# Weighing all four pairs of an attention tile in one block, in a mixed attention and feed-forward kernel

**Profile.** The page is one execution under the profiler, slowest core; times in us unless marked ns, Lnnn a source line. Parts: engine busy times, 40 slices in busy tenths (PEclk is TensorE's granted clock), DMA queues, the critical chain, the costliest instruction groups (busy, mean ns, idle before and its releaser), DMA issues.

```text
span 607.5 us, 11655 instructions
## 1 busy us (share of the span) xinstructions
PE 599.7 (99%) x3485; PEld 515.8 (85%) x3485; DVE 440.4 (72%) x946; ACT 381.6 (63%) x778; POOL 294.4 (48%) x227
## 2 busy tenths in 40 slices
PE   8999999999999999999999999999999999999997
PEld 6887888888888888888888899989898989989895
DVE  8768788788878887764764667667876668876664
ACT  5766666666766666654455378565776656765663
POOL 7236655556565556645654444525344342535341
PEclk9999999999999999999999999999999999999999
DMA  7956755223333221013223300000010000100001
GB/s 173 229 176 211 206 141 139 70 80 90 80 84 88 70 70 45 0 52 126 78 98 105 104 1 2 0 1 1 1 71 1 0 2 1 69 2 1 0 0 69
DMA packets 20046, 41.51 MB, mean 68 GB/s; under 512 B 3040, under 2 KB 9312, under 8 KB 20000
## 3 DMA queue, kind: packets, MB, share of 16 engines
q1 hardware_dynamic: 19424, 40.75, 23.1%
q10 hardware_dynamic: 576, 0.20, 0.2%
HBM read 37.80 MB, written 3.15 MB: 67 GB/s over the span
## 4 chain that ended last, share of the span: by engine, by line
PE 94%; DVE 3%; issue 1%; ACT 1%; DVEq 0%; ACTq 0%
PE ps_y L676 14%; PE ps_y L668 14%; PE ps_y L670 14%; PE ps_h L640 7%; PE ps_h L648 7%; PE ps_h L653 7%; PE ps_h L873 4%; PE ps_h L872 4%; PE ps_h L871 4%; PE ps_b L585 3%; PE ps_b L576 2%; PE ps_s L873 2%; PE ps_s L872 2%; PE ps_s L871 2%; PE ps_y L612 1%; PE ps_s L565 1%
## 5 line engine op out<-in xcount | busy, mean ns | idle before, releaser
L668 PE MATMUL ps_y<-g_hi,wout_hi 128*128 128x512 f32 x384 | 150.1, 391 | 0.1
L670 PE MATMUL ps_y<-g_hi,wout_lo 128*128 128x512 f32 x384 | 149.9, 390 | 0.0
L676 PE MATMUL ps_y<-g_lo,wout_hi 128*128 128x512 f32 x384 | 106.1, 397 | 0.0
L1458 DVE TENSOR_SCALAR g_hi<-square,gate 128x512 fp32r<-128x512 f32 x48 | 50.5, 1053 | 63.1 <-ACT square L1039 63.1
L1627 POOL TENSOR_TENSOR k_lo<-qk_raw,qk_hi 128x512 fp32r<-128x512 f32 x31 | 45.9, 1482 | 89.7 <-DVE qk_hi L1164 89.7
L1645 POOL TENSOR_TENSOR wout_lo<-w_raw,wout_hi 128x512 fp32r<-128x512 f32 x48 | 64.5, 1343 | 46.2 <-ACT wout_hi L1013 46.2
L668 PEld LDWEIGHTS ps_y<-g_hi,wout_hi 128*128 128x128 f32 x384 | 72.2, 188 | 15.3 <-issue 0.8
L670 PEld LDWEIGHTS ps_y<-g_hi,wout_lo 128*128 128x128 f32 x384 | 72.2, 188 | 14.2
L676 PEld LDWEIGHTS ps_y<-g_lo,wout_hi 128*128 128x128 f32 x384 | 69.9, 188 | 12.9
L1639 POOL TENSOR_TENSOR win_parts<-w_raw,win_parts 128x512 fp32r<-128x512 f32 x48 | 66.0, 1376 | 15.8 <-ACT win_parts L910 13.5
L1093 ACT ACTIVATE relu<-h_sums 128x512 f32<-128x512 f32 x48 | 30.4, 633 | 59.7 <-DVE h_sums L1523 57.5
(11 more groups left out here) (191 smaller groups left out, 1459.8 us busy)
## 6 DMA issues: line engine op xcount, KB each, us to landing
w_raw<-w_in SPq DMA_DIRECT2D x32, 512.0 KB, 3.9
qk_raw<-qk_in SPq DMA_DIRECT2D x67, 192.0 KB, 3.4
values<-v_in SPq DMA_DIRECT2D x40, 132.0 KB, 2.9
out<-staged SPq DMA_DIRECT2D x12, 256.0 KB, 2.3
w_raw<-qk_in SPq DMA_DIRECT2D x4, 192.0 KB, 5.8
qk_raw<-qk_in SPq DMA_DIRECT2D x4, 128.0 KB, 3.5
w_raw<-qk_in SPq DMA_DIRECT2D x4, 128.0 KB, 2.9
values<-v_in SPq DMA_DIRECT2D x6, 66.0 KB, 2.5
```

What stands on the lines that cost most here:

```text
L668: nc.tensor.matmul(ps_y[:, k, 0:n], wout_hi[:, j % 2, k * P:(k + 1) * P], g, start=bank_read is not None, stop=False)
L670: nc.tensor.matmul(ps_y[:, k, 0:n], wout_lo[:, j % 2, k * P:(k + 1) * P], g, start=False, stop=False)
L676: nc.tensor.matmul(ps_y[:, k, 0:n], wout_hi[:, j % 2, k * P:(k + 1) * P], g_lo[:, j % 2, 0:n], start=False, stop=stop).then_inc(down_done, 1)
L1458: nc.vector.tensor_scalar(g_hi[:, j % 2, 0:size], squares, s_gate, b_gate, ALU.mult, ALU.add).then_inc(g_hi_done, 1)
```

**Starting point.**

- time, median of 3 runs: 609.31 us (609.3 to 609.45)
- profiled execution, its own time: 609.36 us
- its span: 607.5 us
- PE, PEld busy: 599.7 us (99%), 515.8 us (85%)
- DVE, ACT, POOL busy: 440.4 us (72%), 381.6 us (63%), 294.4 us (48%)
- chain that ended last: PE 94%, DVE 3%, issue 1%, ACT 1%
- granted TensorE clock: 0.9 or more of full speed in all 40 slices

**Computes.**

```python
def _attn_ref(q, k, v, n_global, n_local):
    scores = scale * np.matmul(q, k.transpose(0, 1, 3, 2)) + bias[None]
    scores = np.where(keep, scores, -1000000000.0)
    scores = scores - np.max(scores, axis=-1, keepdims=True)
    a = np.exp(scores)
    a = a / (np.sum(a, axis=-1, keepdims=True) + 1e-09)
    return np.matmul(a, v).astype(np.float32)

x = attn_out.transpose(0, 2, 1, 3).reshape(B * S, H * D)
h = x @ w_in;  g = s * np.maximum(h, 0.0) ** 2 + b;  x = g @ w_out      # layer 1
h = x @ w_in2; g = np.maximum(h, 0.0) ** 2;          out = g @ w_out2   # layer 2
```

**Patch.** Behind the lead, the four pairs of a tile are weighed in one block of 32 instructions in the first step of the next tile, where before two were weighed in its third step and two in the next tile's first. The results fill all of `ps_b` (128x512), and one ScalarE and one VectorE split of that size take the place of two of 128x256. The transposed probabilities of the third and fourth pair are kept in a free part of `values`. Only the first step's transposes now wait for a split; the others wait for the copy of the transposes before. The loads of values are issued ahead of the next tile's queries and keys, a tile ahead of their use, and in the first round some weight loads no longer stand behind a load of values.

```diff
--- before.py
+++ after.py
@@ -346,7 +346,7 @@

             new = attention and u < L2 - 1 and not (u == 0 and is_first(g) and j == 0)
-            pending = new and j % 2 == 0 or (attention and u == L2 - 1 and is_first(g) and j == 0)
+            pending = (new or attention and u == L2 - 1 and is_first(g)) and j == 0
             return new, pending, pending and is_first(g) and j == 0

         def is_last_pair(u, g, j):
@@ -363,16 +363,14 @@

         def out_of_head(bank, j, h):
-            return bank[h * D:(h + 1) * D, (j % 2) * P:(j % 2 + 1) * P]
-
-        def couples(tile, j):
-            return 2 * (tile - LEAD) + j // 2
-
-        def couple_part(x, tile, j):
-            return xt_part(x, tile - 1 if j == 0 else tile)[:, (j - 2) % HP:(j - 2) % HP + 2]
-
-        def couple_out(bank):
-            return bank[:, 0:2 * P].rearrange("p (k n) -> p k n", n=P)
+            return bank[h * D:(h + 1) * D, j * P:(j + 1) * P]
+
+        def tile_out(bank):
+            return bank.rearrange("p (k n) -> p k n", n=P)
+
+
+        def turned(j):
+            return probs_t[:, j] if j < 2 else flat(values[:, HP:], (j - 2) * 4 * P, 4 * P)

@@ -412,9 +410,9 @@

         @block.sync
         def _(sp):
-            def load_values(n, j, after_lead):
-
-                wait(sp, pv_ready, n - 2 * HP + 1 if after_lead else n - 3)
+            def load_values(n, j):
+
+                wait(sp, pv_ready, n - 2 * HP + 1 if isinstance(n, int) and n < LED + HP else n - 3)
                 sp.dma_start(values[:, j], v_in[bass.ds(n, 1)].rearrange("o p n -> (o p) n")).then_inc(v_loaded[j], 16)

             def load_led(n):
@@ -429,7 +427,7 @@
                 wait(sp, pv_ready, n - 2 * HP + 1)
                 columns = VC if n >= SP_PAIRS else VC // 2
                 sp.dma_start(led_values(n)[:, 0:columns], v_in[n, :, 0:columns]
-                             ).then_inc(led_v_loaded[place(n)], 16)
+                             ).then_inc(v_loaded[0] if n == LED else led_v_loaded[place(n)], 16)

             def load_pair(n, j, before_split):

@@ -442,7 +440,6 @@
                 for rows in (slice(0, D), slice(D, P)):
                     sp.dma_start(qk_raw[rows, j], qk_in[pair].rearrange("o p n -> (o p) n")
                                  ).then_inc(qk_loaded[j], 16)
-                load_values(n, j, before_split and n < LED + HP)

             def load_weights(layer, g, j):

@@ -467,6 +464,7 @@
                 sp.dma_start(gate[:, 0:2], sb_in).then_inc(gate_loaded, 16)
                 for n in range(LED + 1, LED + HP):
                     load_pair(n, n % 4, True)
+                    load_values(n, n % 4)
                     load_weights(0, 0, n - LED - 1)
                 load_weights(0, 0, 3)
                 load_pair(LED + HP, 0, True)
@@ -477,11 +475,17 @@
                     load_pair(LED + HP + j, j, False)
                     load_weights(0, 2, j)
                 for j in range(4):
+                    load_values(LED + HP + j, j)
+                for j in range(4):
                     load_pair(LED + 2 * HP + j, j, False)
                     load_weights(0, 3, j)
                 with sp.Fori(LEAD + 3, NT) as tile:
                     for j in range(4):
+                        load_values(HP * (tile - 1) + j, j)
+                    for j in range(4):
                         load_pair(HP * tile + j, j, False)
+                for j in range(4):
+                    load_values(HP * (NT - 1) + j, j)
             with sp.Else():

                 for n in range(AHEAD):
@@ -583,7 +587,7 @@
                     for h in range(2):
                         first = 2 * seg * VB + VB - D + h * D
                         last = nc.tensor.matmul(out_of_head(bank, j, h), v[:, first:first + D],
-                                                probs_t[:, j % 2, (2 * seg + h) * P:(2 * seg + h + 1) * P],
+                                                turned(j)[:, (2 * seg + h) * P:(2 * seg + h + 1) * P],
                                                 start=(seg == 0), stop=(seg == 1))
                 last.then_inc(pv_ready, 1)

@@ -630,7 +634,7 @@
                 if opens:

                     if attention:
-                        pe.wait_ge(xp_hi_done, HP * NG * u // 2)
+                        pe.wait_ge(xp_hi_done, NG * u)
                     else:
                         pe.wait_ge(xt_hi_done, (tokens[0] + tokens[1]) // P)

@@ -641,7 +645,7 @@
                                      start=(k == 0), stop=False)
                 if opens:
                     if attention:
-                        pe.wait_ge(xp_lo_done, HP * NG * u // 2)
+                        pe.wait_ge(xp_lo_done, NG * u)
                     else:
                         pe.wait_ge(xt_lo_done, (tokens[0] + tokens[1]) // P)
                 for k in range(KC):
@@ -807,21 +811,16 @@
                     score_products(n, j, ps_s)
                 if pending:
                     pe.wait_ge(pt_copied, n)
-                    for ago in (2, 1):
-                        c = (j - ago) % HP
-                        if isinstance(n, int) and n - ago == LED:
-                            pe.wait_ge(led_v_loaded[place(LED)], 16 * (LED // PLACES + 1))
-                            weigh_scaled(c, ps_b, led_values(LED))
-                        else:
-                            pe.wait_ge(v_loaded[c], 16 * (tile - LEAD + (1 if j and c else 0)))
-                            weigh_scaled(c, ps_b, values[:, c])
+                    for c in range(HP):
+                        pe.wait_ge(v_loaded[c], 16 * (tile - LEAD))
+                        weigh_scaled(c, ps_b, values[:, c])

                 def turn():
                     if new:
-                        if j % 2:
+                        if j or is_first(g) and u == 0:
                             pe.wait_ge(pt_copied, n)
                         else:
-                            pe.wait_ge(xp_lo_done, couples(tile, j))
+                            pe.wait_ge(xp_lo_done, tile - LEAD)
                         transpose_scaled(n, j, ps_b)

                 if boundary:
@@ -943,6 +942,12 @@
                     nc.scalar.activation(probs[:, j % 2, h * WIN:h * WIN + keys], scores[:, j % 2, h * WIN:h * WIN + keys],
                                          ACT.Exp, bias=nmax[:, j % 2, h:h + 1], scale=-1.0).then_inc(probs_ready, 1)

+            def copy_turned(n, j, bank):
+                act.wait_ge(pt_ready, n + 1)
+
+                act.wait_ge(pv_ready, max(n - HP + 1, LED) if isinstance(n, int) else n - HP + 1)
+                nc.scalar.copy(turned(j), bank).then_inc(pt_copied, 1)
+
             def copy_pt(n, j, bank, columns=4 * P):
                 act.wait_ge(pt_ready, n + 1)

@@ -954,9 +959,9 @@
                 nc.scalar.copy(xt_part(x_hi, tile), bank.rearrange("p (k n) -> p k n", n=P)
                                ).then_inc(xt_hi_done, 1)

-            def split_couple_hi(n, tile, j, bank):
+            def split_tile_hi(n, tile, bank):
                 act.wait_ge(pv_ready, n)
-                nc.scalar.copy(couple_part(x_hi, tile, j), couple_out(bank)).then_inc(xp_hi_done, 1)
+                nc.scalar.copy(xt_part(x_hi, tile), tile_out(bank)).then_inc(xp_hi_done, 1)

             def lead():
                 t_bank, s_bank = (ps_b, ps_y[:, 1]), (ps_s, ps_y[:, 0])
@@ -1013,7 +1018,7 @@
                 nc.scalar.copy(wout_hi[:, j % 2], raw_weights(4 * g + j)[:, CT:]).then_inc(wout_hi_done, 1)
                 new, pending, boundary = pair_work(u, g, j, attention)
                 if pending:
-                    split_couple_hi(n, tile, j, ps_b)
+                    split_tile_hi(n, tile - 1, ps_b)
                 if new:
                     exponentials_to_scale(n, j, ps_s)
                 if is_first(g) and j == 1 and not attention and u:
@@ -1028,7 +1033,7 @@
                     for k in range(KC):
                         split_y_hi(u, s + 1, k)
                     if new:
-                        copy_pt(n, j, ps_b)
+                        copy_turned(n, j, ps_b)
                 act.wait_ge(h_ready, s + 1)

                 wait(act, square_done, s)
@@ -1209,10 +1214,10 @@
                     nc.vector.tensor_scalar(probs[:, j % 2, h * WIN:(h + 1) * WIN], bank[:, h * WIN:(h + 1) * WIN],
                                             inverse[:, h:h + 1], None, ALU.mult).then_inc(probs_scaled, 1)

-            def split_couple_lo(tile, j, bank):
-                dve.wait_ge(xp_hi_done, couples(tile, j))
-                nc.vector.tensor_tensor(couple_part(x_lo, tile, j), couple_out(bank), couple_part(x_hi, tile, j),
-                                        ALU.subtract).then_inc(xp_lo_done, 1)
+            def split_tile_lo(tile, bank):
+                dve.wait_ge(xp_hi_done, tile - LEAD + 1)
+                nc.vector.tensor_tensor(xt_part(x_lo, tile), tile_out(bank), xt_part(x_hi, tile), ALU.subtract
+                                        ).then_inc(xp_lo_done, 1)

```

(2 more changed lines are left out.)

**Effect.** The edit hardly moved the run time (-0.13%).

| | before | after |
|---|---|---|
| time, median | 609.41 us (609.27 to 609.63, 20 runs) | 608.62 us (608.4 to 608.83, 20 runs) |
| ratio | | 0.9987 (95%: 0.9981 to 0.9993) |
| span of the profiled execution | 607.5 us | 607.0 us |

The change is worth 0.79 us, faster by 0.13%; 2.5 us was forecast (609.3 to 606.8). Three lines of the page of the kernel after: the span, TensorE's busy time, and the chain that ended last by engine.

What follows compares the result with a forecast made beforehand. TensorE, busy 99% of the span, was taken to bound the attention rounds. 609.3 - 3.3 (eight fewer interruptions) + 0.5 (round boundary) = 606.5, stated as 606.8 us because part of the 0.41 us may belong to each matmul; range 606.0 to 608.3.

Steps and rivals of the forecast that it cites:

- An interruption of the stream of large matmuls costs 0.41 us of its own, and eight go: Attention's weighing blocks: entering and leaving each costs an estimated 0.41 us; 16 blocks become 8, saving 3.3 us.
- Ordinary steps keep a reserve, since TensorE moves back by the added block: Tile's first step: VectorE's split grows by at most 0.42 us, TensorE moves back 0.87 us, so no wait.
- 0.5 us may be lost at the boundary of two rounds: At the boundary of two rounds, where transposes stand early in the step, 0.5 us may be lost, once.
- Loads a tile ahead are not waited for: Values, wanted a step later and loaded a tile ahead, should not be waited for; no time was added.
- The strongest way to slower, splits late by 0.6 us in each of seven tiles: Longer first step makes key or probability splits 0.6 us late in seven tiles, giving 610.5 us; chance of slower 0.06.

**Why the prediction missed: the saving came, and a ring of the other engines took three quarters of it back.**

The time fell from 609.41 to 608.62 us, by 0.79 us, where 606.8 us was forecast, 2.5 us below 609.3, with a range down to 606.0 and up to 608.3. The direction was right, the size was three times too large.

**The main cause.** A tile of the attention has four steps, and a step in which TensorE weighs finished pairs (a block) is longer than one in which it does not, 6.38 us. In the kernel after the change three steps without a block follow each other in every tile. The ring of VectorE and ScalarE that each attention step needs (relu, square, gate, its low part, negated scores of the next step, exponentials, next relu) lasts 6.74 us, so VectorE falls 0.36 us further behind in each. It starts the negated scores 1.27 us into the second step, 1.64 into the third and 2.00 into the fourth, and there TensorE's transposes wait and the step takes 6.72 us instead of 6.38. Before the change steps of 7.66 and 6.38 us alternated, 14.04 together, where two turns of the ring need 13.5, and the lateness went 1.08, 1.43, 1.05 us, never far enough to hold TensorE. Such waits cost 2.4 us in all; the saving was 3.2 us; the difference is the 0.8 us that was measured. Shown by shortening the ring: with two of VectorE's gate operations cut to 64 of 512 columns the kernel after took 605.96 us, 2.7 us less, and the kernel before with the same cut 609.04 us, only 0.4 less. With GpSimd's operation beside the gate cut instead, from 512 to 64 columns, the kernel after took 606.39 us, and VectorE's untouched gate operation g_hi 0.67 us instead of 1.63.

**The first step's part in it.** The ring alone would not have cost so much. The larger split of x stands ahead of the cast of the next keys in VectorE's order, GpSimd's three operations follow that cast, and VectorE's gate is held up beside them: its second operation took 1.52 us in the first step, where it takes 0.54 with GpSimd out of its way. With the split made twice the kernel took 612.67 us, 4.05 us more. The gate still began 6.94 us into the first step, as with one split, but its first operation took 1.36 us instead of 0.78 beside GpSimd's later row, and the second step's negated scores started 1.85 us in instead of 1.27. With the split moved behind the cast and the scaled probabilities, all work kept, it took 606.88 us, the gate's second operation 0.54 us; the lateness began at 0.78 us, ended at 1.50 and cost nothing in the fourth step. So both are needed for the loss: a ring longer than a short step, and a late start out of the first step. Removing either one brings the fourth step back to 6.38 us. The kernel before with the split moved took 609.45 us, no change: its ordinary steps had no wait to remove.

Point by point:

- *An interruption of the stream of large matmuls costs 0.41 us of its own, and eight go.* Right. A step with two pairs cost 1.28 us more than one without, a step with four pairs 2.16 us, so 0.40 us is saved each time. With the ring shortened in both kernels the change was worth 3.1 us.
- *Ordinary steps keep a reserve, since TensorE moves back by the added block.* This is the step that failed: the sum had no term for it, and it cost 2.4 us. The reserve was worked out for the first step alone, where it held: that step was 8.54 us long and its transposes never waited. It left out the third step, which lost its block of 1.28 us and with it the pause in which VectorE and ScalarE caught up. That they were close to their limit could be read from the trace before: from the negated scores of a step without a block to those of the next step it was 6.73 us (128.06 to 134.79), while the step itself was 6.38 us long.
- *0.5 us may be lost at the boundary of two rounds.* Not in the way foreseen: the boundary step took 8.53 us like the others, and the 0.4 us by which the step behind it is longer than 6.38 us was there before the change too. But the two steps after that one, of which the first had a block before, took 6.75 and 6.47 us, together 0.46 us more than two of 6.38: the negated scores started 1.97 us into the first of them, as in the kernel before (1.95), where the block left time for it. That this comes near the 0.5 us is luck; it is a part of the 2.4 us.
- *Loads a tile ahead are not waited for.* Right: no wait of TensorE in the kernel after ends with a transfer.
- *The strongest way to slower, splits late by 0.6 us in each of seven tiles.* The kind of loss was named rightly, the place was not: TensorE waits for the scaled probabilities of the fourth step, 0.34 us in the ordinary tile, and in the first step for nothing. The forecast's own sum would also have given 606.5 + 7 x 0.6 = 610.7 us and not 610.5.

**What to carry to other kernels.**

When work is gathered from two steps into one, look at the steps that become shorter, not only at the one that becomes longer: each needs the ring of the other engines to fit into its new length, and a ring that is a few per cent longer adds up over the row of short steps until it reaches the bounding engine. The length of such a ring is read from the trace as the distance between two starts of the same instruction in neighbouring short steps. Long work of an engine that others follow goes behind what they wait for: here moving one VectorE operation behind the five that follow it was worth 1.7 us of 608.6, and in the kernel before nothing.

**What the runs showed of the hardware.**

- VectorE's g_hi (the gate's first operation), a 128x512 operation with one input from SBUF, took 0.54 to 0.83 us in all 48 cases when GpSimd's next subtraction was cut to 64 columns, and up to 1.65 us with that subtraction at full length beside it. In the case of 1.63 us it had started 0.06 us before GpSimd's operation and ended 0.28 us after it. The Trainium skill, SBUF — State Buffer, section SBUF: two separate sides, says that VectorE and GpSimd take one shared pair of ports as an exclusive lock, held for a whole instruction, where VectorE's operation is in a 2-port mode or has two inputs from SBUF. The trace agrees as far as that g_hi took 1.0 to 1.1 us longer beside a GpSimd operation of 1.29 us; the mode that it ran in was not measured. One thing is to be seen: the GpSimd operation before (130.97 + 1.29 = 132.26) was still running when g_hi started at 132.16, and the next GpSimd operation, at 132.22, seems to have gone ahead of VectorE's; which of the two held the ports when was not measured.
- It is not g_hi alone. The gate's second operation g_f took 1.52 us instead of 0.54 where it started 0.24 us behind GpSimd's subtraction of 1.48 us (125.99 and 125.75), and ended 0.28 us after it.
- The list of TensorE's waits showed 0.6 us for VectorE's scaled probabilities between 60 and 260 us of the kernel after, while the steps had grown by some 2 us there. Matmuls overlap, and a late one hides in the modelled end of the one before: in the fourth step the last matmul ahead of the transposes starts at 144.45 and is given 0.39 us, so the transposes at 144.94 show as 0.10 us of idle time, though they are 0.28 us late. The distances of the steps' starts show the loss, the list of waits a part of it.
